# Transposing q, k and the experts' x: 32x32 blocks on VectorE in place of 128x128 tiles on TensorE

**Trace summary.** The page is one execution under the profiler, slowest core; times in us unless marked ns, Lnnn a source line. Parts: engine busy times, 40 slices in busy tenths (PEclk is TensorE's granted clock), DMA queues, the critical chain, the costliest instruction groups (busy, mean ns, idle before and its releaser), DMA issues. The chain is left out here.

```text
span 831.3 us, 16229 instructions
## 1 busy us (share of the span) xinstructions
PE 799.9 (96%) x4681; PEld 692.4 (83%) x4682; DVE 474.3 (57%) x1419; ACT 368.1 (44%) x906; POOL 201.7 (24%) x275
## 2 busy tenths in 40 slices
PE   7899999999999999999999999889999999999992
PEld 6888888888888888888888988768888888888871
DVE  7666555775577557755773576835553613416522
ACT  4555554434443444344432323525653624435523
POOL 4457521222222212221222011321111111111111
PEclk9999999999999999999999999989999999999996
DMA  9872222342223222322210540144663416144410
GB/s 181 240 242 58 46 64 52 86 91 62 50 84 92 59 52 92 89 64 60 82 55 4 192 138 1 39 143 154 237 243 128 145 47 233 51 157 180 171 45 21
DMA packets 106437, 87.86 MB, mean 106 GB/s; under 512 B 79138, under 2 KB 80290, under 8 KB 106370
## 3 DMA queue, kind: packets, MB, share of 16 engines
q1 hardware_dynamic: 98530, 74.92, 29.9%
q0 software_dynamic: 4608, 11.32, 4.2%
q10 hardware_dynamic: 3232, 0.79, 0.5%
HBM read 148.68 MB, written 11.46 MB: 193 GB/s over the span
## 5 line engine op out<-in xcount | busy, mean ns | idle before, releaser
L1401 PE MATMUL banks<-xh,win_h 128*128 128x384 f32 x384 | 135.5, 353 | 1.5 <-issue 0.8
L1403 PE MATMUL banks<-xh,win_l 128*128 128x384 f32 x384 | 129.0, 336 | 0.0
L1402 PE MATMUL banks<-xl,win_h 128*128 128x384 f32 x384 | 128.7, 335 | 0.0
L1030 DVE TENSOR_TENSOR gl<-gf,gh 128x384 fp32r<-128x384 f32 x96 | 56.2, 585 | 110.7 <-ACT gh L756 110.7
L1403 PE MATMUL banks<-wout_h,gl 128*128 128x512 f32 x288 | 114.0, 396 | 0.0
L1402 PE MATMUL banks<-wout_l,gh 128*128 128x512 f32 x288 | 113.7, 395 | 0.0
L558 POOL TENSOR_TENSOR sm<-sm,rr 128x384 f32<-128x384 f32 x48 | 48.4, 1007 | 267.6 <-DVE rr L955 267.3
L1401 PE MATMUL banks<-wout_h,gh 128*128 128x512 f32 x288 | 112.7, 391 | 0.0
L756 ACT CAST gh<-gf 128x384 fp32r<-128x384 f32 x96 | 49.3, 513 | 140.4 <-PE banks L1403 86.1
L749 ACT ACTIVATE gf<-banks 128x384 f32<-128x384 f32 x96 | 47.2, 491 | 139.0 <-PE banks L1403 136.7
L1271 DVE TENSOR_TENSOR hTl<-banks,hTh 128x512 fp32r<-128x512 f32 x48 | 31.1, 687 | 94.2 <-ACT hTh L879 94.0
(11 more groups left out here) (224 smaller groups left out, 1510.2 us busy)
## 6 DMA issues: line engine op xcount, KB each, us to landing
w1raw<-in_moe_w_dram SPq DMA_DIRECT2D x100, 512.0 KB
w2raw<-in_moe_w_dram SPq DMA_DIRECT2D x100, 512.0 KB
x2T<-unit_embeddings SPq DMA_DIRECT2D x20, 256.0 KB
junk<-unit_embeddings SPq DMA_DIRECT2D x20, 256.0 KB
x_rows<-x SPq DMA_DIRECT2D x6, 768.0 KB, 5.1
wout_raw<-in_moe_w_out_dram SPq DMA_DIRECT2D x4, 1024.0 KB, 7.1
win_raw<-in_moe_w_in_dram SPq DMA_DIRECT2D x3, 1024.0 KB, 10.1
vw<-in_v_dram SPq DMA_DIRECT2D x16, 192.0 KB, 3.0
```

The lines of the kernel that those rows point to most:

```text
L1030: dve.tensor_tensor(gl[c % 2][:], gf[c % 2][:], gh[c % 2][:], ALU.subtract).then_inc(g_split, 1)
L1401: pe.matmul(to, sh, mh, start=start, stop=False)
L1402: pe.matmul(to, sh, ml, start=False, stop=False)
L1403: return pe.matmul(to, sl, mh, start=False, stop=stop)
```

**Timings so far.**

| | before |
|---|---|
| median of 3 runs | 834.2 us (833.33 to 834.5) |
| span of the profiled execution | 831.3 us |
| PE (matmul) busy | 799.9 us, 96% |
| PEld (weight load) busy | 692.4 us, 83% |
| DVE busy | 474.3 us, 57% |
| ACT busy | 368.1 us, 44% |
| POOL busy | 201.7 us, 24% |
| DMA packets, under 512 B | 106437, 79138 |
| software DMA queue | 4608 packets, 4.2% of 16 engines |

**Task.**

```python
def attention(q, k, v):                    # q, k, v: (4, 8, 576, 64)
    scores = 1 / np.sqrt(64) * q @ k.transpose(0, 1, 3, 2)
    rel = pos[:, None] - pos[None, :]
    scores = np.where((rel >= 0) & (rel < 64), scores, -1e9)
    attn = np.exp(scores - max(scores)); attn /= sum(attn) + 1e-9
    return attn @ v                        # -> x (2304, 512)

def dense(x, w_in, w_out):                 # (512, 2048), (2048, 512)
    h = x @ w_in
    return (h - np.tanh(h)) @ w_out        # -> x (2304, 512)

def experts(x, expert_emb, tau, w1, w2):   # w1 (8, 512, 1024), w2 (8, 1024, 512)
    logits = unit(x) @ unit(expert_emb).T / tau
    e, gate = argmax(logits), softmax(logits)[argmax]
    return gate * (np.maximum(x @ w1[e], 0) @ w2[e])   # each token with its own e
```

**Patch.** The 40 woven groups and 23 of the 24 expert tiles are no longer transposed by TensorE. A `transpose` of VectorE turns each block of 32 partitions by 32 elements in place, so whatever else a full transpose moves is done by the loads. q and k arrive as strips of 32 elements (128 B) per row and partition, in eight loads for each part of a unit of two groups instead of four. The rows of x are stored with their elements reordered, and a tile's rows are gathered as four quarter rows, each with its own row numbers, by four indirect DMAs instead of one. The row numbers of the quarters are made once, with four small transposes on TensorE. Tile 0 and the first 8 groups stay as they were. The factor of 1/8 moves from q to the step that masks the scores and takes their maximum, and scores no longer share their PSUM bank with a transpose.

```diff
@@ -216,6 +215,10 @@
         row = [sb(f"row{i}", [P, 1], scope=phase2) for i in range(2)]
         rows = sb("rows", [P, 1], I32, phase2)
         star_y = sb("star_y", [P, DM], scope=phase2)
+        xT = sb("xT", [P, KC * P], scope=phase2)
+        spread = xT[0:NTILE, :].rearrange("n (c p) -> n c p", c=4)
+        ids_all = sb("ids_all", [P, NTILE, 5], scope=phase2)
+        ids = [sb(f"ids{i}", [P, 5], I32, phase2) for i in range(4)]
 
         mstep, dstep = sem("mstep"), sem("dstep")
...
         star_hT_high, star_hT_split, star_y_ready = sem("star_hT_high"), sem("star_hT_split"), sem("star_y_ready")
         star_y_copied, star_y_stored = sem("star_y_copied"), sem("star_y_stored")
 
+        def stored(ap):
+
+            return ap.rearrange("t (p k) -> t k p", k=KC)
...
         def psT(g):
-            return grouped((5, 0)[g % 2] if g < FIRST else 5)
+            return grouped((5, 0)[g % 2])
 
...
@@ -324,7 +333,7 @@
             return (one, 0, GB), (two, GB, 2 * GB)
 
         def loads_of_qk(u):
-            return 4 * len(parts(u))
+            return 8 * len(parts(u))
...
                 eng.dma_start(to[:, start:end, h, :], blocks[:, at:at + end - start, :]).then_inc(loaded, 16)
+
+        def strips(u):
+            return qk[buffer_of(u)][:].rearrange("p b h d -> p (b h d)").rearrange("p (x b c d) -> p x b c d", x=2, b=2 * GB, c=2)
+
+        def load_strips(eng, u, loaded):
+
+            for x, rows_of in enumerate((q, k)):
+                for h in range(2):
+                    for half in range(2):
+                        at = 32 * (2 * h + half)
+                        for w, start, end in parts(u):
+                            first_row = (H * (w // GP) + 2 * (u % PAIRS) + h) * S + GT * (w % GP)
+                            strip = bass.AP(rows_of.tensor, first_row * D + 32 * half, [[D, 32], [32 * D, 2 * (end - start)], [1, 32]])
+                            eng.dma_start(strips(u)[at:at + 32, x, start:end, :, :].rearrange("p b c d -> p (b c) d"), strip).then_inc(loaded, 16)
 
...
             def load_qk_unit(u):
-                wait(sp, qk_transposed, 2 * u - 2 if u >= PAIRS + 2 else 2 * u - 6)
-                for part in parts(u):
-                    load_q(sp, u, part, qk_loaded[u % 2])
-                    load_k(sp, u, part, qk_loaded[u % 2])
+                if u >= PAIRS + 2:
+                    sp.wait_ge(qk_evacuated, 2 * u - 2)
+                else:
+                    sp.wait_ge(qk_transposed, 2 * u - 6)
+                load_strips(sp, u, qk_loaded[u % 2])
 
...
@@ -662,9 +688,16 @@
                 s, buf = at
                 hold(pool, ids_taken, s + 1)
 
-                hold(pool, xg_transposed, s - 1)
-                pool.indirect_dma_start(out=xg[buf % 2][:], out_offset=None, in_=x2_dram,
-                                        in_offset=bass.IndirectOffsetOnAxis(ap=ids[buf][:, 0:1], axis=0)).then_inc(gathered[buf % 2], 16)
+                if isinstance(s, int) and s == 0:
+                    pool.indirect_dma_start(out=xg[0][:], out_offset=None, in_=x2_dram,
+                                            in_offset=bass.IndirectOffsetOnAxis(ap=ids[0][:, 0:1], axis=0)).then_inc(gathered[0], 16)
+                    return
+                if isinstance(s, int) and s == 2:
+                    pool.wait_ge(xg_transposed, 1)
+                hold(pool, xg_turned, s - 2)
+                for c in range(4):
+                    pool.indirect_dma_start(out=xg[buf % 2][:, c * P:(c + 1) * P], out_offset=None, in_=x2_dram.rearrange("t (a d) -> (t a) d", a=4),
+                                            in_offset=bass.IndirectOffsetOnAxis(ap=ids[buf][:, c + 1:c + 2], axis=0)).then_inc(gathered[buf % 2], 16)
 
...
                 for st in range(2):
-                    act.copy(x2[:, st, :], acc[st]).then_inc(acc_copied, 1)
+                    act.copy(stored(x2[:, st, :]), acc[st].rearrange("t (k p) -> t k p", k=KC)).then_inc(acc_copied, 1)
 
...
+                first = isinstance(s, int) and s == 0
+                if first:
+                    act.wait_ge(xg_transposed, 1)
+                else:
+                    act.wait_ge(xg_turned, s)
                 wait(act, hid_ready, s - 1)
-                act.copy(xgh[buf % 2][:], psXG.rearrange("p (k t) -> p k t", k=KC)).then_inc(xg_high, 1)
+                act.copy(xgh[buf % 2][:], (psXG if first else xT[:]).rearrange("p (k t) -> p k t", k=KC)).then_inc(xg_high, 1)
 
...
                 wait(act, y_stored[buf % 2], 16 * (2 * r + (i + ahead) // 2) if not isinstance(s, int) else 16 * (s // 2))
                 act.activation(y[buf % 2][:], psY[buf % 2], ACT.Copy, scale=gate[buf][:, 0:1]).then_inc(y_copied, 1)
 
+            act.wait_ge(tabs_loaded, 16)
+            act.copy(spread.rearrange("n c (a t) -> n c a t", a=4),
+                     tabs[:, 0:2 * P:2].rearrange("n (c t) -> n c t", c=4).unsqueeze(2).broadcast_to((NTILE, 4, 4, 32))).then_inc(tabs_spread, 1)
             act.wait_ge(planned, 1)
             high_w(0, 0, 0, w1raw, w1_loaded, w1h, w1_high, hid_ready)
             high_xg(0, 0, 0)
...
             def evacuate(g):
-                i, hp = g % 2, pair_of(g)
-                dve.wait_ge(qk_transposed, g + 1)
+                i, hp, u, a = g % 2, pair_of(g), g // 2, g % 2
+                if g < FIRST:
+                    dve.wait_ge(qk_transposed, g + 1)
+                elif a == 0:
+                    dve.wait_ge(qk_loaded[u % 2], 16 * sum(loads_of_qk(before) for before in earlier(u)))
 
                 wait(dve, scored, g - 1)
                 for h in range(2):
                     rows = slice(h * D, (h + 1) * D)
-                    dve.tensor_scalar(qbd[i][rows, :, h, :], psT(g)[rows, :, 0:WINDOW], float(D) ** -0.5, None, ALU.mult)
+                    if g < FIRST:
+                        dve.tensor_copy(qbd[i][rows, :, h, :], psT(g)[rows, :, 0:WINDOW])
+                    else:
+                        dve.transpose(qbd[i][rows, :, h, :], strips(u)[rows, 0, GB * a:GB * a + GB, :, :].rearrange("p b c d -> p b (c d)"))
                 wait(dve, scored, g if g % 2 else g - FIRST + 2)
                 if window_of(g) % GP:
                     carries[0] += 1
                     dve.tensor_copy(kT[hp][:, 0, :], kT[hp][:, GB, :]).then_inc(carried, 1)
                     dve.wait_ge(carried, carries[0])
-                dve.tensor_copy(kT[hp][:, 1:1 + GB, :], psT(g)[:, :, WINDOW:P]).then_inc(qk_evacuated, 1)
+                if g < FIRST:
+                    dve.tensor_copy(kT[hp][:, 1:1 + GB, :], psT(g)[:, :, WINDOW:P]).then_inc(qk_evacuated, 1)
+                else:
+                    dve.transpose(kT[hp][:, 1:1 + GB, :], strips(u)[:, 1, GB * a:GB * a + GB, :, :].rearrange("p b c d -> p b (c d)")).then_inc(qk_evacuated, 1)
 
...
-                                                    -1.0, -2.0 * MASKED, ALU.add, ALU.min, nmx[:, g % 4, u:u + 1])
+                                                    -float(D) ** -0.5, -2.0 * MASKED, ALU.add, ALU.min, nmx[:, g % 4, u:u + 1])
                 if units[-1] == GB - 1:
                     last.then_inc(maxed, 1)
...
-                dve.tensor_copy(ids[buf][:], ids_all[:, ds(s, 1)]).then_inc(ids_taken, 1)
+                of = slice(0, 1) if isinstance(s, int) and s == 0 else slice(0, 5)
+                dve.tensor_copy(ids[buf][:, of], ids_all[:, ds(s, 1), of].rearrange("p s c -> p (s c)")).then_inc(ids_taken, 1)
 
             changes_and_slots = {}
...
                 dve.wait_ge(xg_high, s + 1)
-                dve.tensor_tensor(xgl[buf % 2][:], psXG.rearrange("p (k t) -> p k t", k=KC), xgh[buf % 2][:], ALU.subtract).then_inc(xg_split, 1)
+                dve.tensor_tensor(xgl[buf % 2][:], turned.rearrange("p (k t) -> p k t", k=KC), xgh[buf % 2][:], ALU.subtract).then_inc(xg_split, 1)
+
+            def turn_xg(r, i, ahead):
+
+                at = tile(r, i, ahead)
+                if at is None:
+                    return
+                s, buf = at
+                nth = 2 * r + (i + ahead) // 2 if not isinstance(s, int) else s // 2
+                dve.wait_ge(gathered[buf % 2], 64 * nth + (64 if buf % 2 else 16))
+                dve.wait_ge(xg_split, s)
+                dve.transpose(xT[:].rearrange("p (k c t) -> p k c t", k=KC, c=4),
+                              xg[buf % 2][:].rearrange("p (c d k) -> p k c d", c=4, k=KC)).then_inc(xg_turned, 1)
 
             take_ids(0, 0, 0)
+            dve.wait_ge(spread_transposed, 1)
+            dve.tensor_scalar(ids_all[:, :, 1:5].rearrange("p s c -> p c s"), quarter_ids, 4.0, quarter[:, 0:1], ALU.mult, ALU.add).then_inc(ids_ready, 1)
+            dve.wait_ge(ids_ready, 2)
             take_ids(0, 0, 1)
             dve.wait_ge(planned, 1)
             low_w(0, 0, 0, w1raw, w1h, w1l, w1_high, w1_split)
@@ -1295,6 +1361,7 @@
 
             def expert_step(r, i):
                 low_hT(r, i)
+                turn_xg(r, i, 1)
```

(68 more changed lines are left out.)

**Effect.** The kernel now needs 4.6% more time.

The changed kernel took 872.1 us (median of 4 runs, 870.97 to 876.62) against 834.2 us: a ratio of 1.046, with a 95% interval of 1.0446 to 1.0481. The profiled execution's span is 870.9 us where it was 831.3.

A forecast was written before the change was run, and what follows sets the result against it. The prediction took TensorE to bound the kernel wherever the change acts: 834.2 - 21.9 (removed transposes) + 6 (start) + 1 (weight splits) + 4 (empty tiles) = 823.3 us. It forecast 823 us, range 813 to 831.

The forecast's parts named there:

- TensorE bounds the kernel wherever the change acts: Block and expert stages: TensorE's instructions run end to end, so time comes off only where TensorE issues less.
- The removed work: Transposes off TensorE: 12.0 us over 40 woven groups, 8.1 plus 1.8 us over 23 expert tiles; together 21.9 us.
- the slower matmul behind: Expert tiles: the slower first matmul behind the transposes gives perhaps 0.08 us a tile back, 1.8 us.
- VectorE's new work: SBUF reads for q and k and one new transpose a tile should hide, VectorE being busy two thirds or less.
- The start's mechanism: Start: 16 more strip issues take about 11 us of queue, w_in's third piece goes 10 us later; 6 us stall.
- the price of the gathers: Expert stage: four gathers a tile instead of one cost 1 us beside weight splits and about 4 us behind the last live tile.
- 3 us more before it lands: Expert tiles: four gathers of 984 ns in place of one delay a tile's x by 3 us.
- mostly hides, except beside weight splits (1 us in all): Live expert tiles: the gathers' delay mostly hides, costing 1 us in all beside weight splits.
- the empty tiles: Behind the last live tile, gathers pace the empty tiles: about 4 us added.
- The tail: End of the expert stage, behind the last live tile: gathers pace the empty tiles, about 4 us added.
- The way to the other side that I named: Late gathers delay weight splits, 3 us over half of 23 tiles, plus 10 us start: about 857 us; slower 0.11.

The follow-up runs named there:

- the woven part alone: Only the woven groups' part of the change, with the expert stage of the kernel before: 832.4 us, ratio 0.9978 against the kernel before.

**Why the prediction was wrong.**

The main cause of the measured outcome: four gathers a tile instead of one, with VectorE's transpose, which waits for the last of them, placed ahead of the weight splits, the low part of x and the next tile's row numbers. VectorE stood for 114.6 us in 23 places. With the transpose alone moved behind those steps the same work took 831.2 us, and with one gather a tile (which fetches rows in the wrong order, so that only its time counts) 825.7 us, against 872.1 us.

Point by point:

- "TensorE bounds the kernel wherever the change acts" was true of the kernel before and not of the changed one. In the expert stage TensorE's idle time went from 18.4 to 59.9 us.
- The removed work was sized well. A woven group lost 0.30 us of issue, and a block in which no stall lies took 83.0 us before and 80.9 us after, which is 0.26 us for each of 8 groups, or 10.6 us over 40 where 12.0 were forecast. An expert tile lost 0.35 us and the slower matmul behind; of the 9.9 us forecast, the expert stage with one gather a tile showed 7.1 (279.6 us from the first gather to the end, against 286.8).
- VectorE's new work does hide. Its transposes of 64x192 and 128x192 take 0.37 and 0.38 us, as the copies from PSUM did with 0.36, and with 23 transposes of 1.09 us the kernel still ran at 825.7 us.
- The start's mechanism was right, and its size partly luck. 6 us were forecast from a third piece of w_in (the dense layer's first weights) issued 10 us later; it was issued 5.7 us later, because sixteen strip issues took 9.1 us of the queue where the eight that they replace took 6.0. Putting this load ahead of the second unit of strips took the woven part alone from 832.4 to 825.9 us, and did nothing for the kernel before. By the forecast's own times (used at 41.57 us, wanted near 49) a load that is used 5.3 us later would have cost nothing; it cost 6.5. In the changed kernel's own profile TensorE stood for only 2.3 us there, in that of the woven part alone for 5.1.
- Missed: the stall of 3.84 us near 260 us, behind 16 strip loads in one go. The block it lies in took 86.6 us where its neighbours took 80.9. With the start it gave back most of the block stage's gain, so that the woven part alone came to 832.4 us.
- The step that failed is the price of the gathers. I charged "3 us more before it lands" and said that this "mostly hides, except beside weight splits (1 us in all)", with 4 us more for the empty tiles: 5 us in all. Four gathers in place of one cost 46.4 us, 41.4 more than charged, of the 48.8 us between forecast and result. Two things were wrong in it. The size: three more issues come 1.26 us apart, 3.8 us, and the last gather landed 2.5 us after its issue where the DMA engines were busy for 16% of the time but 6.0 us after where weights came in and they were busy for 80%. And the shape: I compared the delay with a tile's 12 us as if it were paid once, and did not follow VectorE's order round. The numbers for tile n+2 are handed out behind the transpose of tile n+1, so the delay enters the next tile's gathers too. The way from the row numbers through gathers, landing, transpose and split to the next row numbers took 17.6 us in a tile with a new expert, and 30.0 to 32.3 us for such a tile and the next, where TensorE needed 24.4. There are seven such pairs, and TensorE's seven stalls of 2.0 to 5.3 us before a first product stand one behind each split of w1. So the place was named ("beside weight splits") and priced at 1 us.
- The longer stalls then cost again: after 5.26 us of waiting, TensorE's matmuls came at the granted clock's lower level, 1.2 GHz, for 5.7 us. The same level followed three more of the seven stalls, of 3.8 to 5.2 us; behind the other three, of 2.0 to 2.7 us, the granted clock stayed at 1.00. The expert stage's mean granted clock went from 0.97 to 0.93. The Trainium skill describes this in "TensorE: Matmul & The Clock Gate", section "HAM oscillation — how this bites in real kernels": waits between bursts of matmuls throttle the array and each burst then begins cold. The trace agrees for the four longer stalls, with matmuls 0.42 us apart behind that of 5.26 us and 0.23 us otherwise.
- The tail was near: from the last tile's row numbers to the end it took 23.6 us before and 29.3 us after, 5.7 us more against 4 forecast.
- The way to the other side that I named, VectorE waiting in order for late gathers, is what happened, and I gave it 857 us and a small chance (0.11 for slower). It was charged with 3 us in half of the tiles; VectorE's wait was 5.0 us on average in all 23. The trace of before could have told: VectorE got to the place of the new transpose between 3.7 and 9.4 us after the tile's gather began (13.9 for the first tile; 5.7 in the median), and one gather landed in 3.9 us in the median. With the 3 us that the forecast gave to the other three gathers the last would land 6.9 us after the first began, which is too late in 14 of the 23 tiles.

Still open: how the 31 to 36 us of TensorE's waits for its operands in the expert stage divide between the late low part of x and the late weight splits, both of which stand behind the same wait; and what took back most of the gain when the loads behind the stall near 260 us were put ahead of the strips.

**What to carry to other kernels.**

Before a wait is put into an engine's program, list what that engine does behind it, and ask whether one of these things starts the transfer that the next such wait is for: if so, the delay goes round, and what counts is the length of the ring and not the length of one wait against the step. Splitting a gather multiplies issues in a row on one engine, so its indices must be handed out a step earlier, from buffers that wait for nothing else, while what else that engine issues (here the scatter) must not be pushed behind it. Count the issues of a transfer that is cut into strips as well as its bytes, and look at what is next in that queue.

**What the runs showed of the hardware.**

- Four gathers on GpSimd start 1.26 us apart, 0.95 us busy and 0.30 between. Their size hardly matters to GpSimd: a gather of 128 rows of 2 KB took 0.98 us and one of 512 B 0.95 us. The Trainium skill ("DMA: Bandwidth & Descriptors", section "Latency and other measured facts") gives about 1 us to the first byte of a DMA issued from GpSimd; the trace is in line with it, with 0.95 us of GpSimd's time for the issue, but no view here shows the first byte.
- ScalarE's copy of x from PSUM took 0.59 us for 128x512 elements with contiguous writes and 1.11 us with writes 16 bytes apart. VectorE's transpose of 128x512 read at the same stride took 1.09 us, and one of 128x192 read in runs of 32 took 0.38 us: 2.7 times the elements in 2.9 times the time, so these rows show no such cost of the stride for the transpose.
- Cutting rows of q and k from 256 B to 128 B runs raised the packets of SP's queue from 98530 to 131042, a third more, but in the woven part alone, whose span is that of before, its share of 16 engines only from 29.9% to 31.9%. What cost time was what stood in the queue behind the strips' issues, 0.55 us each on SP: with one load put ahead of them the woven part took 6.5 us less.
